# Pooled attention and a feed-forward layer: the values of a pair in seven visits, with other orders at the start and the end

### What is the reference?

```python
# q, k, v: (4, 8, 1152, 64) float32; w_in: (512, 2048); w_out: (2048, 512)
q_pool = q.reshape(B, H, S // 2, 2, D).mean(axis=3)          # 576 queries a head
scores = scale * np.matmul(q_pool, k.transpose(0, 1, 3, 2))
scores = scores - np.max(scores, axis=-1, keepdims=True)
attn = np.exp(scores)
attn = attn / (np.sum(attn, axis=-1, keepdims=True) + 1e-09)
x = np.matmul(attn, v)                                       # heads side by side: (2304, 512)
h = x @ w_in
sp = np.where(h > 20.0, h, np.log1p(np.exp(np.minimum(h, 20.0))))
out = (h * np.tanh(sp)) @ w_out
```

### Which lines change?

Visits to an even unit's values go from five to three, those to an odd unit stay at four. On VectorE the sum and reciprocal of a tile come ahead of its copy of turned probabilities, and the copy of x moves there from ScalarE. At the start TensorE makes 24 transposes of the identity before the keys are in, the first scores wait for a third of the queries, and the second pair's keys and queries are turned three steps later or more; the first query loads are split over two queues. At the end the first feed-forward unit is issued ahead of a step's values, and the second one step later.

```diff
-    VISITS = [[(0, 2), (2, 4), (4, 6), (6, 8), (8, 9)], [(0, 3), (3, 5), (5, 7), (7, 9)]]
+    FIRST_QUERIES = {0: 1, 2: 2, 6: 3}
+    WARM = 24
+    VISITS = [[(0, 3), (3, 6), (6, 9)], [(0, 3), (3, 5), (5, 7), (7, 9)]]
     K_AT = [1, 2, 4]
     Q_AT = [3, 5, 7]
+    FIRST_K_AT = [3, 4, 5]
+    FIRST_Q_AT = [6, 7, 8]
...
-        if step % 9 in K_AT:
-            return "keys", 3 * p + K_AT.index(step % 9)
...
+        k_at, q_at = (K_AT, Q_AT) if step >= 9 else (FIRST_K_AT, FIRST_Q_AT)
+        if step % 9 in k_at:
+            return "keys", 3 * p + k_at.index(step % 9)
...
-        HIDDEN_AT = [N_TILES, N_TILES + 2]
+        HIDDEN_AT = [N_TILES, N_TILES + 3]
...
+            load_q_tail(sp, 0, 0)
             load_k(0, (0,))
...
                 if r % 9 == 0:
                     pe.wait_ge(k_done, 3 * (p + 1))
-                    pe.wait_ge(q_done, 3 * (p + 1))
+                if r % 9 in FIRST_QUERIES:
+                    pe.wait_ge(q_done, 3 * p + FIRST_QUERIES[r % 9])
...
+            for n in range(WARM):
+                pe.transpose(ring[n % 3][:, 0:PART], ident[:], ident[:])
             for i in range(3):
                 turn_keys(i)
-            for i in range(3):
+            turn_queries(0)
+            scores(0)
+            for i in range(1, 3):
                 turn_queries(i)
 
             for step in range(STEPS):
-                if step < N_TILES:
+                if 0 < step < N_TILES:
                     scores(step)
+                if step in HIDDEN_AT:
+                    hidden(HIDDEN_AT.index(step))
                 for u, j in visits(step):
                     values(u, j)
                 turn(step)
-                if step in HIDDEN_AT:
-                    hidden(HIDDEN_AT.index(step))
...
             def w_out_hi_part(n):
+                act.wait_ge(x_done, UNITS)
                 act.wait_ge(w_out_loaded[n], 16)
...
-            load_q_pair(act, 0)
+            load_q_main(act, 0)
+            load_q_tail(act, 0, 1)
             load_k_half(act, 0, 1)
             for i in range(3):
                 keep_keys(i)
-            for i in range(3):
-                keep_queries(i)
+            keep_queries(0)
...
                 if step < N_TILES:
                     exps(step, 0)
                     exps(step, 1)
-                for u, j in visits(step):
-                    if j == len(VISITS[u % 2]) - 1:
-                        keep_x(u)
+                if step == 0:
+                    keep_queries(1)
+                    keep_queries(2)
...
+            def keep_x(u):
+                b, g = divmod(u // 2, HP)
+                dve.wait_ge(pv_done, 2 * visits_through(u))
+                c0 = b * MAIN + u % 2 * 2 * PART
+                last = dve.tensor_copy(xT[:, g, c0:c0 + 2 * PART], o_ps[:, 0:2 * PART])
+                if u % 2 == 1:
+                    c0 = TAIL0 + b * TAIL
+                    last = dve.tensor_copy(xT[:, g, c0:c0 + TAIL], o_ps[:, 2 * PART:width(u)])
+                last.then_inc(x_done, 1)
...
                     max_tile(step)
+                if 0 <= step - SUM_LAG < N_TILES:
+                    sum_tile(step - SUM_LAG)
+                for u, j in visits(step):
+                    if j == len(VISITS[u % 2]) - 1:
+                        keep_x(u)
                 if 0 <= step - LAG < N_TILES:
                     keep_turned(step - LAG)
-                if 0 <= step - SUM_LAG < N_TILES:
-                    sum_tile(step - SUM_LAG)
```

### Where does the old version spend its time?

How to read it: one execution, slowest core, us unless ns; L and a number is a source line. 1 busy time by engine, 2 the same in 40 slices (tenths; PEclk the granted TensorE clock), 3 DMA queues, 4 the chain that set the end, 5 groups by cost and what they waited for, 6 DMA issues and landing times.

```text
span 877.9 us, 19365 instructions
## 1 busy us (share of the span) xinstructions
PE 852.1 (97%) x7406; PEld 610.4 (70%) x7406; DVE 454.1 (52%) x976; ACT 473.4 (54%) x1245; POOL 396.9 (45%) x484
## 2 busy tenths in 40 slices
PE   5899999999999999999999999999999999999998
PEld 3566656666666665555556688888888888888996
DVE  2777877778777877888783433311121112111210
ACT  4889988998899988888883421220012001200121
POOL 1889988898888988898784000000000000000000
PEclk8999999999999999999999999999999999999999
DMA  7922231222313232122100500010001000100011
GB/s 155 254 56 75 64 83 42 69 69 71 82 30 83 59 80 61 51 64 48 28 3 1 192 1 1 1 48 1 1 1 48 1 1 1 48 1 1 1 49 25
DMA packets 92315, 42.67 MB, mean 49 GB/s; under 512 B 77632, under 2 KB 83776, under 8 KB 92224
## 3 DMA queue, kind: packets, MB, share of 16 engines
q1 hardware_dynamic: 90576, 40.55, 17.7%
q10 hardware_dynamic: 1648, 0.89, 0.5%
HBM read 36.70 MB, written 4.72 MB: 47 GB/s over the span
## 4 chain that ended last, share of the span: by engine, by line
PE 91%; DVE 2%; ACT 2%; POOL 2%; issue 1%; DMA 1%; SPq 0%; ACTq 0%; POOLq 0%; DVEq 0%
PE o_ps L626 17%; PE s_ps L518 16%; PE ring L561 8%; PE s_ps L650 8%; PE s_ps L651 7%; PE s_ps L652 7%; PE ring L672 5%; PE ring L673 5%; PE ring L671 5%; PE ring L572 3%; PE o_ps L672 2%; PE o_ps L671 2%; PE o_ps L673 2%; PE ring L566 1%; ACT probs L718 1%
## 5 line engine op out<-in xcount | busy, mean ns | idle before, releaser
L464 POOL TENSOR_TENSOR probs<-probs,factor 128x1152 f32<-128x1152 f32 x144 | 303.6, 2108 | 11.3
L718 ACT ACTIVATE probs<-s_ps,neg_max 128x576 f32<-128x576 f32 x288 | 211.8, 744 | 41.5 <-DVE neg_max L831 39.0
L831 DVE TENSOR_REDUCE neg_max<-s_ps 128x1 f32<-128x576 f32 x288 | 205.4, 752 | 13.1 <-PE s_ps L518 11.6
L518 PE MATMUL s_ps<-kT,qT 64*128 64x288 f32 (+1 forms) x1280 | 187.5, 430 | 7.5 <-ACT probs L718 6.5
L773 ACT ACTIVATE t_sb<-s_ps 128x1024 f32<-128x1024 f32 x36 | 36.9, 1026 | 252.9 <-PE s_ps L652 252.9
L626 PE MATMUL o_ps<-pT,v 128*64 128x320 f32 (+1 forms) x1152 | 170.8, 418 | 2.5 <-ACT pT L734 2.1
L882 DVE CAST g_hi<-t_sb 128x1024 fp32r<-128x1024 f32 x36 | 25.0, 694 | 264.1 <-PE ring L673 261.7
L561 PEld LDWEIGHTS ring<-ident,probs 64*128 64x128 f32 x2304 | 109.5, 138 | 64.5 <-issue 60.6
L849 DVE COPY pT<-ring 128x512 f32<-128x512 f32 x144 | 99.5, 691 | 88.7 <-PE ring L561 87.2
L734 ACT ACTIVATE pT<-ring 128x512 f32<-128x512 f32 (+1 forms) x288 | 126.4, 440 | 27.8 <-PE ring L561 24.2
L626 PEld LDWEIGHTS o_ps<-pT,v 128*64 128x64 f32 x1152 | 70.6, 136 | 87.2 <-ACT pT L734 56.8
(11 more groups left out here) (56 smaller groups left out, 945.8 us busy)
## 6 DMA issues: line engine op xcount, KB each, us to landing
v<-in_v_dram SPq DMA_DIRECT2D x32, 288.0 KB, 3.9
q_raw<-in_q_dram SPq DMA_DIRECT2D x15, 512.0 KB, 3.5
k_raw<-in_k_dram SPq DMA_DIRECT2D x62, 80.0 KB, 2.5
w_in_raw<-in_moe_w_in_dram SPq DMA_DIRECT2D x8, 512.0 KB, 8.1
w_out_raw<-in_moe_w_out_dram SPq DMA_DIRECT2D x8, 512.0 KB, 5.8
out_dram<-o_sb SPq DMA_DIRECT2D x16, 256.0 KB, 2.3
k_raw<-in_k_dram SPq DMA_DIRECT2D x62, 64.0 KB, 2.5
q_tail<-in_q_dram SPq DMA_DIRECT2D x30, 32.0 KB, 3.3
```

The source lines that it names most:

```text
L464: pool.tensor_tensor(pieces, pieces, by, ALU.mult).then_inc(p_ready, 1)
L518: last = pe.matmul(dst, qT[p % 2][rows, q_cols(g, n)], kT[p % 2][rows, k_cols(g, half, j)], start=True, stop=True)
L718: act.activation(probs[r % N_P][:].rearrange("p (a c) -> p a c", a=2)[:, :, j * PW:(j + 1) * PW], scores_of(j), ACT.Exp, bias=neg_max[:, r ...
L831: dve.reduce_max(neg_max[:, r % N_S, j:j + 1], scores_of(j), axis=AX.XY, negate=True).then_inc(max_done, 1)
```

### How fast was the old version?

| | |
|---|---|
| median of 3 runs | 880.12 us |
| the profiled execution's own time | 880.2 us |
| span of its profile | 877.9 us |
| busy: TensorE, its weight loads | 852.1 us (97%), 610.4 us (70%) |
| busy: VectorE, ScalarE, GpSimd | 454.1, 473.4, 396.9 us |
| granted clock of TensorE, 40 slices | 8 tenths in the first slice, 9 or more in the rest |
| chain that ended last | TensorE 91% of the span |

### What happened to the run time?

The edit cost 3.1% of the run time.

The changed kernel takes 907.16 us (median of 4 runs, 905.54 to 909.45) where the kernel before took 879.66 us in the same rounds: a ratio of 1.0313, 95% interval 1.0287 to 1.0339. It is 27.5 us slower.

A forecast was written before the change was run, and what follows sets the result against it. It took TensorE as nearly gapless in the attention, with a loop of scores, maximum, exponential and next scores as the floor of light steps. Sum: 880 + 8 - 4.5 - 0.7 = 883 us, range 871 to 891 in 8 cases of 10.

The forecast's parts named there:

- the earlier sums: Attention, VectorE: maximum no longer waits 0.26 us for the sums; with x leaving ScalarE, credited 0.25 us a pair.
- The visits: Attention pairs: two visits fewer save TensorE 0.4 us a pair, but emptied steps waste 1.2 us a pair.
- the two emptied steps: Steps of a pair left without values: 2.0 us of TensorE's work, floor 2.5 to 2.7, 0.6 us wasted in each.
- last link: Attention: a step's scores need the bank that the exponentials of the step before have read.
- the length of its loop: Attention: scores, maximum, exponential, next scores; taken as the floor of a light step, 2.72 us in the first pair.
- +8: Attention, 15 pairs: net loss of +8 us, about +0.55 us a pair after the 0.25 us credit.
- The start: Before and in first steps: scores begin after a third of the queries, next pair's transposes move later; gains 4 to 5 us.
- The 0.7 for the first feed-forward unit: End of attention: first w_in unit ahead of the last values, worth under 1 us, 0.7 in the sum.
- The other side: Attention: shorter chain lets emptied steps run at 2.0 us, saving 0.4 us a pair; about 869 us; faster by over 0.2%: 0.35.

### Why was the prediction wrong?

The prediction was 883 us, slower by 3; the kernel took 907.16, slower by 27.5. The direction was right, the size was not, and the greater part of the loss was in no term of its sum.

**The main cause.** The earlier sums moved the start of GpSimd's 2.11 us multiplication of the probabilities onto VectorE's 20 subtractions for the low parts of w_in and x. VectorE's sum and reciprocal are what GpSimd waits for. With the copy of turned probabilities now between the reciprocal and the subtraction, the subtraction comes when the multiplication is under way (0.14 to 1.85 us into it), and stands until some 0.27 us after its end: 1.6 us in the mean for w_in's pieces and 1.9 for x's, where a clear one takes 0.41. All 20 were caught, 19 by the multiplication and one by GpSimd's sum of two query rows; before, 4 were, all of w_in. That it is this meeting, and not the early sums as such, the kernel shows in which only the subtractions were moved to right behind the reciprocal: they fell to 0.68 and 0.52 us in the mean, and the time from 907.16 to 886.17 us, 21.0 of the 27.5 us. With the sums put back behind the copy, and the subtractions left where they were, it took nearly the same, 887.02 us.

The Trainium skill has the rule, on the page "SBUF — State Buffer", section "Who interferes with whom": a VectorE instruction with two inputs in SBUF contends with a GpSimd instruction that reads SBUF, and the one that starts first keeps the shared ports for its whole length. The trace agrees: the multiplication keeps its 2.11 us, the subtraction of two SBUF tiles ends 0.27 us after it, and the maxima and copies, which read one tile in PSUM, keep their 752 and 690 ns beside it.

**Why it cost so much at the end of the attention.** It feeds itself. GpSimd's next multiplication waits for a reciprocal, which VectorE reaches only behind the stalled subtraction and the maxima; so GpSimd idles 1.8 us in most steps of the last pair of heads (pair 15, where x is split), then starts just ahead of the next subtraction. Steps there went from 3.0 to 4.5 us: 2.2 of them are the stalled subtraction, and VectorE's maxima, sums and copy behind it take nearly all the rest. The loss was 7.8 us in that pair, and 6.6 in pairs 12 to 14, where w_in is split. Then TensorE waited 4.2 us for the last piece of x before the first feed-forward unit:

```profile
490.87 0.47 PE L662 MATMUL s_ps<-x_hi,w_in_hi 128*128 128x512 f32 x1 [4.23 <-DVE x_lo L882]
```

**The step that failed.** The prediction's sum took the earlier sums as a gain: 0.25 us a pair, together with x leaving ScalarE, because the maximum would no longer wait 0.26 us for them. It put the 20 subtractions at nothing. It looked at what VectorE does next and not at what the reciprocal sets going on GpSimd, nor at the steps with extra work. The gain itself was not there with seven visits (28.49 us a pair with the sums behind the copy, 28.48 with them ahead); with nine visits it is 0.24 us (27.74 and 27.50). So the gain that was priced came only with nine visits, and the loss that was missed is 20 us.

**The visits: right, and a little small.** The prediction said that TensorE alone would save 0.4 us a pair, but that the two emptied steps could not get shorter than 2.5 to 2.7 us, so that each idles 0.6 us. They last 2.60 and 2.81 us and idle 0.56 and 0.67. It had named the wrong last link, though: not the scores wait for the exponentials, but the transposes wait for ScalarE's copies of keys or queries and for GpSimd's probabilities, by the releasers in TensorE's timeline. Behind these copies stands ScalarE's own work. These are the first exponentials of three steps running in the changed kernel:

```profile
223.67 0.74 ACT L735 ACTIVATE probs<-s_ps,neg_max 128x576 f32<-128x576 f32 x1
...
226.31 0.77 ACT L735 ACTIVATE probs<-s_ps,neg_max 128x576 f32<-128x576 f32 x1
...
229.07 0.74 ACT L735 ACTIVATE probs<-s_ps,neg_max 128x576 f32<-128x576 f32 x1
```

They are 2.64 and 2.76 us apart, and ScalarE has no gap over 0.04 us from 222.31 to 230.6 us. So the floor there is a step of ScalarE's work, about what the prediction had taken for the length of its loop; no run made ScalarE's share lighter in these steps, so that is read from the trace and not tested. The prediction put 0.8 us on a pair before its credit (1.2 wasted, 0.4 saved); with the sums behind the copy a pair went from 27.74 to 28.49 us, 0.75. The credit of 0.25 us that it then took off was the mistake above. Seven visits cost 10.4 us with the sums behind the copy, where +8 was said, and 16.1 us with the sums ahead of it.

**The start: a gain of 3 us, and then a stall.** It said 4 to 5 us, for first scores that no longer wait for all queries and for the next pair's transposes leaving the first steps (they moved by one to three steps, the first from step 1 to step 3). The first scores came 3.0 us earlier in the changed kernel, and 1.9 to 3.0 us earlier in four other kernels with the same start. But the third pair's queries are still issued behind 4 MB of w_in, and GpSimd could add them up only 1.1 us earlier than before (39.27 us against 40.37), so part of the lead is waited away. In the second pair (pair 1) GpSimd waits for a transfer (us, times, longest):

```profile
POOL q_sum L455 <- DMA q_tail<-in_q_dram: 4.6, 1, 4.6
```

That wait was 0.9 us before. With early sums VectorE stands behind it too: the sum waits 4.8 us for GpSimd, and the copy that TensorE needs is now behind the sum. That pair took 34.6 us where it had taken 29.0. Up to its end the kernel before needed 67.9 us, the changed one 69.7, with the sums behind the copy 66.6, and with nine visits besides 65.2. With sums and visits as before, the rest of the change gains 3.1 us (876.59 against 879.73), of the 5.2 that were forecast for start and end together. The 0.7 for the first feed-forward unit isn't seen: from the last scores to the end that kernel took 417.55 us, the kernel before 417.43, and the unit that was moved ahead waited 1.5 us for the last piece of x.

**The other side** named in the prediction, emptied steps at TensorE's own 2.0 us and a time of 869 us, did not come about in any kernel: they took 2.6 and 2.8 us with the sums in either place.

**How the parts add.** From 907.16 us, sums back: -20.1; then visits back: -10.4; what is left: 3.1 below the kernel before. In the other order the visits are worth 16.1 and the sums 14.5. By the stages of the single traces the early sums cost less with nine visits for three reasons: they gain 2.4 us in the ten regular pairs (0.2 with seven visits), they lose 10.3 us in place of 13.7 in the last four pairs, and 1.2 in place of 3.1 up to the end of pair 1. Behind the last scores it is the other way round, 5.9 us lost in place of 2.9. That the loss in pair 1 is the clash with the late transfer is read from the waits and was not tried by itself.

### What carries over to other kernels?

When a small operation is moved earlier, ask which engine it releases and what the releasing engine does in the time that follows: here a 0.3 us pair of operations decided when a 2.11 us instruction on GpSimd began. Lay the two engines' timelines side by side in the steps that have extra work, not only in the regular ones. One operation of one shape with two means (777 and 405 ns) in the profile of before is a warning that a stall hides in busy time.

### What did the runs show of the hardware that had not been expected?

A VectorE instruction that is held up by GpSimd shows as a long instruction with no idle time before it: 0.41 us became up to 2.25 us. In pair 15 (450 to 484 us) the waits of VectorE name TensorE alone (2.2 us in three waits), though the eight pieces of x were busy 12 us longer than before (15.3 us against 3.2). TensorE paid once more after its 4.2 us wait: in the stretch from 491.4 to 494.7 us the granted clock was 0.52, about the lower of its two levels (1.2 GHz), and products started 0.43 us apart in place of 0.23; from 495.1 us it was 1.00 again.

```profile
486.70:490.80 4.10, 0.00 (x0) 0.00 (x0) 4.02 (x10) 2.39 (x7) 2.64 (x3) 1.00 0.00 0
491.40:494.70 3.30, 3.30 (x9) 2.55 (x8) 0.00 (x0) 0.00 (x0) 2.05 (x1) 0.52 0.00 0
495.10:497.50 2.40, 2.40 (x12) 1.96 (x11) 0.00 (x0) 0.00 (x0) 0.00 (x0) 1.00 0.00 0
```

These are windows of the trace after: from and to, length, busy us (and instructions) of TensorE, its weight loads, VectorE, ScalarE and GpSimd, then the granted clock, the share of the DMA engines and GB/s.
